# Two heads' row maxima first, then one threshold instruction for both: a softmax reordered on VectorE

## The diff under test

VectorE takes A's row maximum, does the parts of point 1, takes B's row maximum, and only then writes the thresholds of both heads with one instruction over two columns, and the two biases one behind the other. One semaphore stands for both thresholds.

```diff
-            def softmax(n, t, hh):
+            def row_max(n, t, hh):
 
                 i = 2 * (t % 2) + hh
+                dve.wait_ge(scored[hh], n * T + t + 1)
+                dve.tensor_reduce(mx[:, i:i + 1], ps_s[hh][:, 0:S], AX.X, ALU.max).then_inc(row_max_done[hh], 1)
+
+            def scales(n, t):
+
+                i = 2 * (t % 2)
                 e = n * T + t + 1
-                dve.wait_ge(scored[hh], e)
-                dve.tensor_reduce(mx[:, i:i + 1], ps_s[hh][:, 0:S], AX.X, ALU.max).then_inc(row_max_done[hh], 1)
-                dve.wait_ge(row_max_done[hh], e)
-                dve.tensor_scalar(sc[:, i:i + 1], mx[:, i:i + 1], -0.5 * APART, SSCALE, ALU.is_gt,
-                                  ALU.mult).then_inc(scale_done[hh], 1)
-                dve.wait_ge(scale_done[hh], e)
-                dve.tensor_scalar(nb[:, i:i + 1], mx[:, i:i + 1], sc[:, i:i + 1], -1.0, ALU.mult,
-                                  ALU.mult).then_inc(soft_ready[hh], 1)
+                for hh in range(2):
+                    dve.wait_ge(row_max_done[hh], e)
+                dve.tensor_scalar(sc[:, i:i + 2], mx[:, i:i + 2], -0.5 * APART, SSCALE, ALU.is_gt,
+                                  ALU.mult).then_inc(scale_done, 1)
+                dve.wait_ge(scale_done, e)
+                for hh in range(2):
+                    dve.tensor_scalar(nb[:, i + hh:i + hh + 1], mx[:, i + hh:i + hh + 1], sc[:, i + hh:i + hh + 1], -1.0,
+                                      ALU.mult, ALU.mult).then_inc(soft_ready[hh], 1)
...
                         if what == "A max":
-                            softmax(n, t, 0)
+                            row_max(n, t, 0)
                         elif what == "B max":
-                            softmax(n, t, 1)
+                            row_max(n, t, 1)
+                            scales(n, t)
```

More of the change, by code:

```diff
@@ L241, in fused_kernel @@
     row_max_done = [sem("row_max_doneA"), sem("row_max_doneB")]
-    scale_done = [sem("scale_doneA"), sem("scale_doneB")]
+    scale_done = sem("scale_done")
     soft_ready = [sem("soft_readyA"), sem("soft_readyB")]
```

## The program it belongs to

```python
mask = q_bucket[:, :, :, None] == k_bucket[:, :, None, :]
scores = scale * np.matmul(q, k.transpose(0, 1, 3, 2))
scores = np.where(mask, scores, -1000000000.0)
scores = scores - np.max(scores, axis=-1, keepdims=True)
attn = np.exp(scores)
attn = attn / (np.sum(attn, axis=-1, keepdims=True) + 1e-09)
return np.matmul(attn, v).astype(np.float32)
```

## The kernel as it stood

| what | value |
|---|---|
| median of 3 runs | 913.62 us (911.8 to 914.52) |
| the profiled execution's own time | 916.37 us |
| its span in the trace | 914.8 us |
| TensorE matmuls busy, of the span | 891.3 us (97%) |
| VectorE busy | 712.3 us (78%) |
| ScalarE busy | 549.8 us (60%) |
| in 60 to 110 us (attention): TensorE, VectorE, ScalarE busy of 50 us | 49.94, 45.72, 39.52 us |
| in 210 to 240 us (attention's last pair and routing): the same, of 30 us | 28.04, 28.34, 22.10 us |
| row maximum, 96 times, mean | 953 ns |
| exponential, 96 times, mean | 991 ns |

### Profiler output for the unedited kernel

The page is one execution under the profiler, slowest core; times in us unless marked ns, Lnnn a source line. Parts: engine busy times, 40 slices in busy tenths (PEclk is TensorE's granted clock), DMA queues, the critical chain, the costliest instruction groups (busy, mean ns, idle before and its releaser), DMA issues.

```text
span 914.8 us, 17751 instructions
## 1 busy us (share of the span) xinstructions
PE 891.3 (97%) x5360; PEld 770.6 (84%) x5361; DVE 712.3 (78%) x1460; ACT 549.8 (60%) x1093; POOL 452.9 (50%) x365
## 2 busy tenths in 40 slices
PE   5999999999999999999999999999899999999998
PEld 4888888888876888888888888888799999999997
DVE  7888988899788677777776667755988788787776
ACT  4788787878762444434433344433777877777775
POOL 5733452444444665647546556516665653653221
PEclk9899999999999999999999999999899999999999
DMA  7884454453336988977978778729210200200000
GB/s 180 217 248 121 128 145 133 118 144 82 116 128 218 300 288 283 296 258 249 317 240 271 233 246 278 233 77 287 92 47 24 81 24 0 80 23 1 36 1 34
DMA packets 85212, 143.60 MB, mean 157 GB/s; under 512 B 12578, under 2 KB 44578, under 8 KB 84642
## 3 DMA queue, kind: packets, MB, share of 16 engines
q1 hardware_dynamic: 44528, 72.58, 26.3%
q0 software_dynamic: 19328, 54.53, 18.4%
q10 hardware_dynamic: 21298, 15.74, 6.0%
HBM read 122.90 MB, written 19.92 MB: 156 GB/s over the span
## 4 chain that ended last, share of the span: by engine, by line
PE 90%; DVE 5%; ACT 2%; issue 1%; DMA 1%; POOL 1%; ACTq 0%; POOLq 0%; DVEq 0%
PE ps_s L1274 18%; PE ps_o L1300 18%; PE ps_s L1370 14%; PE ps_t L1126 7%; PE ps_t L1355 7%; PE ps_o L1139 7%; PE ps_s L1355 4%; PE ps_m L1355 3%; PE ps_s L1117 3%; PE ps_s L1118 3%; PE ps_m L1093 2%; PE ps_o L1147 1%; DVE mx L1501 1%; POOL x_slots L738 1%; PE ps_s L1300 1%
## 5 line engine op out<-in xcount | busy, mean ns | idle before, releaser
L632 POOL TENSOR_TENSOR w_r<-raw,w_r 128x1024 f32 (+1 forms) x72 | 171.9, 2400 | 111.9 <-DMA raw<-in_moe_w 48.5
L1274 PE MATMUL ps_s<-w_r,xT 128*128 (+1 forms) x744 | 173.9, 390 | 0.1
L1300 PE MATMUL ps_o<-w_r,hT 128*128 x720 | 168.4, 390 | 0.0
L1274 PEld LDWEIGHTS ps_s<-w_r,xT 128*128 128x128 f32 x744 | 139.6, 188 | 29.6 <-issue 0.8
L1300 PEld LDWEIGHTS ps_o<-w_r,hT 128*128 128x128 f32 x720 | 135.1, 188 | 27.8
L958 ACT ACTIVATE h_sb<-ps_s 32x256 f32<-32x256 f32 x232 | 86.7, 374 | 114.6 <-PE ps_s L1274 112.2
L1746 DVE TENSOR_SCALAR h_sb<-ps_s 32x256 f32<-32x256 f32 x232 | 98.5, 425 | 72.4 <-PE ps_s L1274 69.6
L1370 PE MATMUL ps_s<-w_r,g_r 128*128 128x512 f32 x549 | 139.2, 399 | 3.7 <-DVE g_r L1858 3.7
L793 POOL TENSOR_TENSOR m<-q,g_r 128x384 f32<-128x384 f32 x64 | 65.3, 1020 | 117.0 <-DVE g_r L1846 116.7
L1370 PEld LDWEIGHTS ps_s<-w_r,g_r 128*128 128x128 f32 x549 | 102.9, 190 | 22.9 <-issue 4.0
L855 ACT ACTIVATE probT<-ps_t 128x768 f32<-128x768 f32 x93 | 75.6, 813 | 48.7 <-PE ps_t L1126 48.7
(11 more groups left out here) (281 smaller groups left out, 1564.7 us busy)
## 6 DMA issues: line engine op xcount, KB each, us to landing
w_r<-in_moe_w POOLq DMA_DIRECT2D x32, 1024.0 KB, 8.4
raw<-in_moe_w SPq DMA_DIRECT2D x56, 512.0 KB, 3.8
q_in<-in_q SPq DMA_DIRECT2D x56, 176.0 KB, 3.4
k_in<-in_k SPq DMA_DIRECT2D x56, 176.0 KB, 3.5
y_slots<-y_sb ACTq DMA_DIRECT2D x31, 256.0 KB, 3.8
xg<-x_slots ACTq DMA_DIRECT2D x116, 64.0 KB, 3.7
raw<-in_moe_w SPq DMA_DIRECT2D x16, 256.0 KB, 3.3
raw<-in_moe_w_in SPq DMA_DIRECT2D x8, 512.0 KB, 4.9
```

The costliest lines, as they stand in the source:

```text
L632: pool.tensor_tensor(of_chunk(buf, 1, n), raw[:, par, :], of_chunk(buf, 0, n).bitcast(F), ALU.subtract).then_inc(split_done, 1)
L1274: mm = pe.matmul(ps_s[0][:, o * 512:o * 512 + 512], xT[:, par, part, c * P:c * P + P], w_r[:, buf, wpart, col:col + 512], start=(c == 0 an ...
L1300: mm = pe.matmul(y_bank(i), hT_of(i)[:, half, c * P:c * P + P], w_r[:, buf, whalf, col:col + DM], start=(c == 0 and half == 0 and whalf == 0),
```

## Measured

Slower: a run takes 2.9% more time than it did.

The changed kernel takes 941.58 us (median of 4 runs, 938.24 to 942.15) against 914.07 us before in the same comparison: a ratio of 1.0287, 95% interval 1.0265 to 1.0309, or 27.5 us more.

What follows compares the result with a forecast made beforehand. TensorE was taken to bound the attention. Short slack +2 us, filling and draining +1.4 us, VectorE work saved in the last two pairs -1 us: together about +2.4 us on 913.62, expected 916.0 us, range 911.5 to 921.0.

Steps and rivals of the forecast that it cites:

- TensorE bounds the attention: Attention, where the change acts: TensorE work is 99.7% of the chain of waits between 100 and 160 us.
- VectorE's saving: VectorE in each attention step: one threshold fewer and biases not waiting singly, some 0.38 us, not coming back one for one.
- The next scores of A: TensorE's scores at 218.50, taken as what A's exponential must be ready for, its sum's read ending at 218.01 before.
- a slack of 0.37 us: Room between A's exponential and A's next scores in the step shown, said to be used up, but little more.
- The exponential's delay: A's exponential on ScalarE, behind B's row maximum, released near 217.3 instead of 216.94.
- 0.1 to 0.2 us at two steps of each of eight pairs: Attention steps where slack is short: the lost time there, estimated to add 2 us in all.
- The threshold's price: The two-column threshold on VectorE, counted as 0.19 us ahead of a bias of 0.25 us.
- The way to the other side: Routing in the last pairs: VectorE limits, 0.38 us less in 12 steps, up to 4 us gained; faster by over 0.3%: 0.13.
- The 1.4 us for filling and draining: Attention pipeline's filling and draining, where A no longer runs ahead: about 0.7 us lost at each.

## Afterwards

### Why the prediction was wrong

The main cause of the measured 27.5 us is in two parts. The larger, 17.3 us, is the order: A's exponential cannot start until B's row maximum is done, which turns two short loops into one long one through VectorE, ScalarE and TensorE, longer than TensorE's work in a step. With both maxima first and one-column thresholds, that is with the order alone, the kernel took 931.02 us against 913.68. The smaller, about 10 us, is the width: the threshold over two columns waits for GpSimd's running instruction, and splitting it took the kernel from 941.58 to 931.02 us. The split holds for the new order: wide thresholds in the old order, 96 of them in place of 48, cost 23.2 us.

- **That TensorE bounds the attention, and that VectorE's saving does not come back, was right of the kernel before.** TensorE's work was 99.7% of the chain of waits between 100 and 160 us; after the change the row maxima on VectorE led that chain with 26.9%. Even the saving did not come: VectorE's busy time rose from 712.3 to 716.7 us, for a wait inside an instruction counts as its duration. The saving was also sized too high, at 0.38 us a step: threshold and bias took 0.40 us for one head before (217.30 to 217.70), 0.80 us for two, and 0.60 us for both in the step that begins at 131.00 after (134.77 to 135.37, with 0.06 us of waiting).
- **"The next scores of A" as what follows the exponential was the step that failed first.** The prediction held A's later exponential against a slack of 0.37 us up to these scores. Two pieces stand between: on ScalarE the copy of the output behind A's exponential, and on TensorE the turn of this output ahead of A's scores. The trace of before had it (rows below): the copy ran from 217.91 to 218.19 and the turn began at 218.30, a slack of at most 0.11 us and not 0.37. The exponential's delay, forecast as about 0.36 us, was already too much; in steps with mask bits, counted from A's scores, it came 0.37 to 0.52 us later with the order alone (4.14 to 4.30 us against 3.77 or 3.78). After the change the turn's matmul waited for the copy 35 times, 18.4 us in all, where before only one weight load did, for 0.3 us. A run that moved the copy to VectorE shortened the loop in some steps (5.41 us), and in others VectorE, with one instruction more in its list, took its place (6.02 us); the time was 928.93 us, against 931.02 with the copy on ScalarE.

```profile
217.91 0.28 ACT L867 ACTIVATE oT<-ps_o 128x128 f32<-128x128 f32 x1
...
218.30 0.48 PE L1147 MATMUL ps_o<-turn_w,oT 128*128 128x160 f32 x2
```

- **"0.1 to 0.2 us at two steps of each of eight pairs" was the term that was mis-sized.** This was the forecast's price of the lost slack, some 2 us in all. The loss comes in every step: those with mask bits, four of six, went from 5.34 us to 5.71 to 5.87 with the order alone, the other two from 4.95 and 4.65 to 5.00. A pair's period went from 30.95 to 33.26 us, 2.3 us where I had 0.2 to 0.4. Four steps of each of eight pairs, 0.36 against 0.11 us of slack, would have been 8 us (an estimate from the rows of before). I had compared one delay with one slack; what counts is the length of the whole round, A's scores to A's next scores, against TensorE's work in a step. Added up from the rows of a step of the change, it is A's scores and the way to VectorE 1.01 us, maximum and mask bits up to B's maximum 1.70, B's maximum up to the threshold 1.06, threshold and bias up to the exponential 0.52, exponential up to the copy 0.98, copy and turn up to the scores 0.59: 5.86 us, against 5.34 of TensorE's work.
- **The late exponential is enough by itself.** With VectorE left as it was and A's exponential held until B's bias, the kernel took 947.89 us against 915.34. So a loss of this kind needs neither a lack of VectorE time nor a shift of B's maximum. That nothing else adds to the order's 17.3 us is not shown.
- **The threshold's price was missing altogether.** I counted the wider instruction as 0.19 us. It took up to 1.58 us, 10.0 us in all above 0.17 us each; of the 29 long ones 26 began while a GpSimd instruction ran and ended 0.025 to 0.030 us behind its end. In the old order, wide thresholds alone took the kernel to 936.88 us against 913.68. The Trainium skill, "SBUF — State Buffer", section "Who interferes with whom", says that a VectorE tensor_scalar in a mode with two ports and a GpSimd instruction exclude each other for the whole instruction. The Trainium skill, "VectorE: DVE Perf Modes", section "Mode 2×_2P", gives as conditions one tensor source, operands in SBUF, and an outermost size other than one that is even, or odd and equal in source and destination. The trace agrees in what can be seen: one column 0.142 to 0.155 us in 96 of 96, 65 of which began while GpSimd worked, two columns up to 1.58 us until GpSimd ends; the port itself no run here shows.
- **The trace of before had a warning that I did not read.** A four-column instruction of the same kind (the softmax's denominators) took 0.13 us in most steps, and in one step of six of the eight pairs 0.71 to 1.17 us; after the change that was 1.32 us. GpSimd's instruction ends at 75.61, this one at 75.64, in the timeline of before:

```profile
73.23 2.38 POOL L656 TENSOR_TENSOR w_r<-raw,w_r 128x1024 fp32r<-128x1024 f32 x1
...
74.93 0.71 DVE L1515 TENSOR_SCALAR den<-rs 128x4 f32<-128x4 f32 x1
```

- **The way to the other side**, VectorE as the limit in the routing of the last two pairs and up to 4 us gained there (909.8 us, below the forecast's own range; 913.62 less 4 is 909.6), did not show: the first expert matmul began 25.7 us later, and from A's first scores to A's last the two pairs took 60.3 us with the order alone and 63.6 us with the change, where they had taken 57.2. The 1.4 us for filling and draining were not measured by themselves.

### What to carry to other kernels

Before delaying an instruction, follow its engine's list and the next one's until the same instruction comes round again, and compare that length with the busiest engine's work per round; the slack is that of the first in-order neighbour behind it, here a 0.27 us copy, and not that of the data's own consumer. Two tiny instructions made into one are not free if the wider form meets another engine: look for an instruction of the same kind and width whose longest duration is far above its median, and at what ends with it. And where TensorE has all of the chain, VectorE time is worth nothing, while the order in which its results come can cost some per cent.

### What was not expected of the hardware

A threshold over 128x2 values waits for a GpSimd instruction that is already running and ends 0.02 to 0.03 us behind it (26 of the 29 long ones): it took 1.13 to 1.14 us in one step of six of the eight pairs, 1.58 us at most, and up to 1.83 us in the run with wide thresholds in the old order, where 33 of 96 waited so. The same over 128x1 took 0.157 us at most in 96 of 96, before, where 39 began while a GpSimd instruction ran, and 0.155 us in the run that split it, where 65 did. The trace has no row for this wait: it is inside the instruction's own duration, so VectorE looks busier with less work (716.7 us in 1412 instructions against 712.3 in 1460).
